# Clustered attention on one core: scores computed once and probabilities turned by TensorE, in place of scores computed twice

### What does this kernel compute?

```python
q_assign = np.argmax(np.einsum('bhsd,hcd->bhsc', q_n, c_n), axis=-1)
k_assign = np.argmax(np.einsum('bhsd,hcd->bhsc', k_n, c_n), axis=-1)
mask = q_assign[:, :, :, None] == k_assign[:, :, None, :]
scores = scale * np.matmul(q, k.transpose(0, 1, 3, 2))
scores = np.where(mask, scores, -1000000000.0)
scores = scores - np.max(scores, axis=-1, keepdims=True)
attn = np.exp(scores)
attn = attn / (np.sum(attn, axis=-1, keepdims=True) + 1e-09)
return np.matmul(attn, v).astype(np.float32)
```

### Which lines change?

Scores are computed once, with queries on the partitions and negated. VectorE copies them from PSUM to SBUF and takes each row's minimum in the same instruction. ScalarE takes the exponential in place and gets the row sums with it. TensorE then turns the probabilities in blocks of 128x128, three to a PSUM tile; ScalarE copies one tile and VectorE the other to SBUF. The product with the values is one fp32 matmul per half of the queries, with 64 columns of values as weights: the first half goes to partitions 0 to 63 of a PSUM bank, the second to 64 to 127. A head's probabilities are turned and used while the next head's scores are computed. The reciprocals of the sums are turned by TensorE from broadcast columns, and VectorE normalizes straight from PSUM. The splits of probabilities and values, the second scores, the way through DRAM, the correction for queries without keys and the sums of values are gone; GpSimd copies the rounded queries in ScalarE's place. The core of the diff:

```diff
+        probs = [sbuf(f"probs{e}", [P, NT, S]) for e in range(2)]
+        probs_t = [sbuf(f"probs_t{x}", [P, HALF]) for x in range(4)]
+        low = [sbuf(f"low{e}", [P, NT]) for e in range(2)]
+        sums = [sbuf(f"sums{e}", [P, NT]) for e in range(2)]
+        sums_eps = sbuf("sums_eps", [P, NT])
+        recip = [sbuf(f"recip{e}", [P, NT]) for e in range(2)]
+        recip_rows = [sbuf(f"recip_rows{e}", [P, S]) for e in range(2)]
...
+        pt = [psum(f"probs_turned_ps{x}", [P, 512])[:, 0:HALF] for x in range(2)]
+        o_ps = [psum(f"output_ps{e}", [P, 512])[:, 0:HALF] for e in range(2)]
...
+        WORK = {(0, 1): ("L", 0), (0, 5): ("R", 0), (0, 7): ("X", 0), (0, 9): ("X", 1),
+                (1, 3): ("X", 2), (1, 5): ("R", 0), (1, 7): ("X", 3)}
+        START = [("X", x, 0) for x in range(4)] + [("L", 0, 0)] + [("X", x, 1) for x in range(4)] \
+            + [("S", t, 0) for t in range(NT)]
...
+            def copy_q(p, b, e):
+                pool.wait_ge(act_parts, 4 * p + 2 * e + 1)
+                own_instruction()
+                pool.tensor_copy(q2[b][e][0:D, :], q1[b][e][0:D, :]).then_inc(q_copied, 1)
...
+            def weigh(n, e, t):
+                act.wait_ge(s_done, NT * n + t + 1)
+                act.activation(probs[e][:, t, :], probs[e][:, t, :], ACT.Exp, bias=low[e][:, t:t + 1], scale=-1.0,
+                               accum_out=sums[e][:, t:t + 1]).then_inc(exp_done, 1)
+
+            def block_out(n, step):
+                act.wait_ge(pt_ready, STEPS * n + step + 1)
+                if later(STEPS * n + step, 4):
+                    act.wait_ge(pv_done, NT * n + step // 2 - 1)
+                copy(probs_t[step % 4][:], pt[0]).then_inc(pt_act, 1)
+
+            def recip_out(n, e, tile):
+                act.wait_ge(recip_turned, n + 1)
                 if later(n, 2):
+                    act.wait_ge(normed, 2 * n - 2)
+                copy(two(recip_rows[e][:]), tile).then_inc(recip_copied, 1)
...
+            def clip(n, e, t, tile):
                 dve.wait_ge(scores_ready, NT * n + t + 1)
                 if later(n, 2):
+                    dve.wait_ge(pt_ready, STEPS * n - STEPS)
+                dve.tensor_scalar(two(probs[e][:, t, :]), tile, -FLOOR, None, ALU.min, ALU.min,
+                                  accum_out=low[e][:, t:t + 1]).then_inc(s_done, 1)
+
+            def block_out(n, step):
+                dve.wait_ge(pt_ready, STEPS * n + step + 1)
+                if later(STEPS * n + step, 4):
+                    dve.wait_ge(pv_done, NT * n + step // 2 - 1)
+                dve.tensor_copy(probs_t[step % 4][:], pt[1]).then_inc(pt_dve, 1)
+
+            def reciprocals(n, e):
+                dve.wait_ge(exp_done, NT * n + NT)
+                if later(n, 1):
+                    dve.wait_ge(recip_done, n)
+                dve.tensor_scalar(sums_eps[:], sums[e][:], 1e-9, None, ALU.add).then_inc(eps_added, 1)
+                dve.wait_ge(eps_added, n + 1)
+                if later(n, 2):
+                    dve.wait_ge(recip_turned, n - 1)
+                dve.reciprocal(recip[e][:], sums_eps[:]).then_inc(recip_done, 1)
+
+            def normalize(n, e, c, b, i):
+                dve.wait_ge(pv_done, NT * n + NT)
+                dve.wait_ge(recip_copied, n + 1)
+                rows, half = slice(D * e, D * e + D), slice(D * c, D * c + D)
+                if isinstance(i, int):
+                    dst = xT[rows, i, b * S + HALF * c:b * S + HALF * c + HALF]
+                else:
+                    dst = xT[rows, :, :].rearrange("p c n -> p (c n)")[:, bass.ds(i * N + b * S + HALF * c, HALF)]
+                dve.tensor_tensor(dst, o_ps[e][half, :], recip_rows[e][half, HALF * c:HALF * c + HALF], ALU.mult) \
+                    .then_inc(normed, 1)
...
+            def recip_rows_of(n, e, tile):
+                pe.wait_ge(recip_done, n + 1)
                 for t in range(NT):
+                    op = pe.transpose(tile[:, t // 3, P * (t % 3):P * (t % 3) + P],
+                                      recip[e][:, t:t + 1].broadcast_to([P, P]), identity[:])
+                op.then_inc(recip_turned, 1)
+
+            def turn_probs(n, e, step):
+                block_no, c = divmod(step, 2)
+                if block_no == 0:
+                    pe.wait_ge(exp_done, NT * n + 3 * c + 3)
+                if later(STEPS * n + step, 2):
+                    pe.wait_ge((pt_act, pt_dve)[c], NT * n + block_no)
+                for t in range(3):
+                    op = pe.transpose(pt[c][:, P * t:P * t + P],
+                                      probs[e][:, 3 * c + t, P * block_no:P * block_no + P], identity[:])
+                op.then_inc(pt_ready, 1)
+
+            def weigh_values(n, e, p, b, i, block_no):
+
+                pe.wait_ge(pt_act, NT * n + block_no + 1)
+                pe.wait_ge(pt_dve, NT * n + block_no + 1)
+                if block_no == 0:
+                    if e == 0:
+                        pe.wait_ge(v_in[b], 16 * i + 16)
+                    if later(n, 2):
+                        pe.wait_ge(normed, 2 * n - 2)
+                for c in range(2):
+                    op = mm(o_ps[e][D * c:D * c + D, :], v_raw[b][:, e, block_no, :],
+                            probs_t[(2 * block_no + c) % 4][:], block_no == 0, block_no == NT - 1)
+                op.then_inc(pv_done, 1)
...
+                    for step in range(STEPS):
+                        turn_probs(n, e, step)
+                        kind, x = work(e, step, p) or (None, 0)
+                        tile = w[u % 2]
+                        if kind:
+                            free(used[u % 2])
+                        if kind == "S":
+                            if e == 0:
+                                scores(p, b, 1, x, tile)
+                            else:
+                                scores(p + 1, nb, 0, x, tile)
+                            used[u % 2] = ("S", n + 1, x)
+                        if kind == "L":
+                            logits_of(p + 1, nb, tile)
+                            used[u % 2] = ("L", p + 1, 0)
+                        if kind == "X":
+                            turn(b, i + 1, x, tile)
+                            used[u % 2] = ("X", p + 2, x)
+                        if kind == "R":
+                            recip_rows_of(n, e, tile)
+                            used[u % 2] = ("R", n, 0)
+                        u += 1 if kind else 0
+                        if step % 2 == 1:
+                            if step >= 3:
+                                weigh_values(n, e, p, b, i, step // 2 - 1)
+                            elif e == 1:
+                                weigh_values(n - 1, 0, p, b, i, NT - 1)
+                            elif later(n, 1):
+                                weigh_values(n - 1, 1, p - 1, nb, i - 1 + b, NT - 1)
...
```

More of the change, by code:

```diff
@@ L34, in two, with attention @@
     return x.rearrange("p (a c) -> p a c", a=2)
-def attention(nc, consts, q, k, v, centroids, recip_dram, xT):
+def attention(nc, consts, q, k, v, centroids, xT):
     ctx = ExitStack()
@@ L84, in attention @@
         c_hl = sbuf("c_hl", [P, P], F32R)
-        c_l0 = sbuf("c_l0", [P, P], F32R)
+        n_hh = sbuf("n_hh", [P, P], F32R)
+        n_l0 = sbuf("n_l0", [P, P], F32R)
         pair_c1 = sbuf("pair_c1", [P, 5, P], F32R)
@@ L132, in attention @@
-        WORK = {(0, 0): [("S", 0), ("S", 1)], (0, 1): [("S", 2), ("S", 3)],
[4 rows of a table removed]
[L138 to L148, removed]
@@ new lines, in later, with work @@
+        def later(n, by):
+            return not isinstance(n, int) or n >= by
+        def work(e, step, p):
+            if step % 2 == 0:
+                return None if e == 1 and isinstance(p, int) and p == NPAIR - 1 else ("S", step // 2)
+            kind, x = WORK.get((e, step), (None, 0))
+            if kind == "L" and isinstance(p, int) and p + 1 >= NPAIR:
+                return None
+            if kind == "X" and isinstance(p, int) and p + 2 >= NPAIR:
+                return None
+            return (kind, x) if kind else None
@@ L179, in load_qk @@
                     sp.wait_ge(turned, 4 * p - 4)
-                for src, dst, done in ((q, q_dup, q_in), (k, k_dup, k_in)):
-                    for e in range(2):
-                        one = slice(2 * i + e, 2 * i + e + 1) if isinstance(i, int) else bass.ds(2 * i + e, 1)
+                for e in range(2):
+                    one = slice(2 * i + e, 2 * i + e + 1) if isinstance(i, int) else bass.ds(2 * i + e, 1)
+                    for src, dst, done in ((q, q_dup, q_in), (k, k_dup, k_in)):
                         tokens = src[b, one].rearrange("h (p t) d -> p (h t) d", p=P)
                         for side in range(2):
-                            sp.dma_start(dst[b][:, NT * e:NT * e + NT, side, :], tokens).then_inc(done[b], 16)
+                            sp.dma_start(dst[b][:, NT * e:NT * e + NT, side, :], tokens).then_inc(done[b][e], 16)
```

(245 more changed lines are left out.)

337 lines of the change are left out of this document (56 added, 281 removed), and 4 rows, old and new, of the table WORK.

### Where does the old version spend its time?

How to read it: one execution, slowest core, us unless ns; L and a number is a source line. 1 busy time by engine, 2 the same in 40 slices (tenths; PEclk the granted TensorE clock), 3 DMA queues, 4 the chain that set the end, 5 groups by cost and what they waited for, 6 DMA issues and landing times. The chain is left out here.

```text
span 980.3 us, 11925 instructions
## 1 busy us (share of the span) xinstructions
PE 875.7 (89%) x3873; PEld 672.5 (69%) x3874; DVE 484.0 (49%) x735; ACT 387.7 (40%) x524; POOL 132.1 (13%) x221
## 2 busy tenths in 40 slices
PE   4699898989989898399999999999469999999996
PEld 3588888878879797288888888887434444444443
DVE  4678788878878777666444343333510101101010
ACT  2477678676867666344342233222001111111111
POOL 6101122111311102100000000000011121211211
PEclk9799999989999899699999999999569999999998
DMA  8030303031210000232110001000696865101010
GB/s 211 16 81 1 97 1 98 19 80 37 60 32 0 17 1 17 88 128 86 44 43 1 1 1 43 0 0 29 226 335 236 318 225 186 43 21 43 26 32 16
DMA packets 82661, 72.04 MB, mean 73 GB/s; under 512 B 53695, under 2 KB 63935, under 8 KB 82626
## 3 DMA queue, kind: packets, MB, share of 16 engines
q1 hardware_dynamic: 79906, 63.72, 20.5%
q0 software_dynamic: 2720, 7.87, 2.4%
HBM read 65.19 MB, written 7.39 MB: 74 GB/s over the span
## 5 line engine op out<-in xcount | busy, mean ns | idle before, releaser
L1333 DVE COPY h_t<-ht_ps 128x512 f32<-128x512 f32 x32 | 22.0, 687 | 213.3 <-PE ht_ps L1385 213.3
L1394 PE MATMUL y_ps<-weights,h_t 128*128 x256 | 114.1, 598 | 2.1 <-issue 2.1
L1376 PE MATMUL h_ps<-weights,xg_t 128*128 x256 | 114.2, 599 | 1.0 <-DVE xg_t L1324 1.0
L560 DVE TENSOR_TENSOR probs_lo<-probs,probs_hi 128x768 fp32r<-128x768 f32 x96 | 98.9, 1038 | 18.2 <-ACT probs_hi L326 17.1
L888 ACT ACTIVATE act_f<-act_f,scale_bias 128x512 f32<-128x512 f32 x48 | 39.2, 816 | 165.4 <-DVE act_f L943 165.4
L400 ACT ACTIVATE probs<-scores_turned_ps 128x768 f32<-128x768 f32 x96 | 77.6, 808 | 64.6 <-PE scores_turned_ps L619 64.2
L522 DVE TENSOR_REDUCE row_max<-work_ps 128x1 f32<-128x768 f32 x96 | 89.1, 951 | 20.9 <-PE work_ps L619 20.4
L619 PE MATMUL work_ps<-k,q 128*128 128x384 f32 (+1 forms) x384 | 87.1, 364 | 11.8 <-ACT k L346 7.0
L1376 PEld LDWEIGHTS h_ps<-weights,xg_t 128*128 128x128 f32 x256 | 49.2, 193 | 63.1 <-issue 63.1
L971 PE MATMUL h_ps<-x_hi,w_hi 128*128 128x512 f32 x192 | 76.8, 400 | 15.9 <-DVE w_lo L902 15.9
L619 PE MATMUL scores_turned_ps<-q,k 128*128 128x384 f32 x384 | 87.0, 349 | 2.3 <-ACT q L326 1.5
(11 more groups left out here) (192 smaller groups left out, 1291.9 us busy)
## 6 DMA issues: line engine op xcount, KB each, us to landing
weights<-in_moe_w_dram SPq DMA_DIRECT2D x16, 2048.0 KB, 10.8
q_dup<-in_q_dram SPq DMA_DIRECT2D x32, 192.0 KB, 3.4
k_dup<-in_k_dram SPq DMA_DIRECT2D x32, 192.0 KB, 3.6
w_stage<-in_moe_w_in_dram SPq DMA_DIRECT2D x16, 256.0 KB, 2.6
w_stage<-in_moe_w_out_dram SPq DMA_DIRECT2D x16, 256.0 KB, 2.9
v_raw<-in_v_dram SPq DMA_DIRECT2D x8, 384.0 KB, 3.8
x_rows<-x SPq DMA_DIRECT2D x12, 256.0 KB, 2.3
recip_all<-recip_rows SPq DMA_DIRECT2D x14, 192.0 KB, 3.3
```

Of the source, the lines that this page charges most:

```text
L560: dve.tensor_tensor(probs_lo[j % 3][:], probs[j % 2][:], probs_hi[j % 3][:], ALU.subtract) \
L1333: dve.tensor_copy(h_t[half][:], ht_ps[half][:]).then_inc(ht_copied, 1)
L1376: op = pe.matmul(h_ps[half][:], xg_t[x][:, a, :], weights[:, bass.ds(base + F2 * a + 512 * half, 512)], start=a == 0, stop=a == KD - 1)
L1394: op = pe.matmul(y_ps[x][:], h_t[f // 4][:, f % 4, :], weights[:, bass.ds(base + W1 + DM * f, DM)], start=f == 0, stop=f == KF - 1)
```

### How fast was the old version?

| what | before |
|---|---|
| median of 3 runs (lowest to highest) | 975.45 us (972.46 to 982.36) |
| span of the profiled execution | 980.3 us |
| TensorE busy in it | 875.7 us (89%) |
| VectorE busy | 484.0 us (49%) |
| ScalarE busy | 387.7 us (40%) |
| GpSimd busy | 132.1 us (13%) |

### What was predicted before the run?

The prediction took TensorE's work plus its waits to set the attention loop: a head falls from 22.4 to 20.4 us, fourteen full heads save 28 us, the tail 8, together 36, giving 938 us (890 to 965).

### Did it help?

Slower: a run takes 0.73% more time than it did.

The median went from 977.35 us (20 runs, 970.19 to 982.85) to 983.53 us (20 runs, 979.61 to 987.64): a ratio of 1.0073, 95% interval 1.0055 to 1.0091. The kernel became slower by 0.7%. The profiled execution of the kernel before took 982.36 us, 5.0 over its median, and that of the kernel after 981.58 us, 2.0 under its own, so the two traces are nearly equally long although the medians are not.

What follows compares the result with a forecast made beforehand.

Steps and rivals of the forecast that it cites:

- the wait: Attention loop: with probabilities a whole head ahead of their product, TensorE should wait about 1 us a head instead of 3.7.
- the sum: TensorE's own work per head in the attention loop: 18.7 us before, 19.4 us after, 0.7 us more.
- The price of the product: Attention loop, product with values: 12 fp32 products of 384 columns, about 0.334 us per two-pass product, 8.0 us a head.
- overlap of the two 64-column halves: Products in different array columns overlap: up to 4 us a head more saved, about 890 us; chance four in ten.
- the tail: End of attention, last output copy to last normalization: 9.7 us before, about 1.5 afterwards, saving 8 us.
- The way to the slower side that was named: Single buffers make TensorE wait 0.8 us in each of 96 blocks: head 24.2 us, about 993 us; no chance of its own.

### Why was the prediction wrong?

The forecast was 938 us (890 to 965); the kernel took 983.53 us, 0.7% more than before. To end within 1% of before had been given 9 chances in 100.

**Main cause.** The change made TensorE's work shorter, but put the small steps that prepare the next pair of heads where TensorE must wait for them. In each pair it stood still for 9.3 us, before it was 4.3, and its mean granted clock over the loop fell from 0.97 to 0.90. A head in the loop thus took 24.6 us (49.1 a pair) where the forecast had 20.4: of the 4.2 us between them 3.7 are standing still. A run with the same instructions, in which the cluster steps on VectorE follow closer on each other and sooner on the logits, and the four mask writes stand where ScalarE waits anyway, took 924.6 us: 58.9 us less than the kernel as it was changed and 5.3% less than before. Standing still came to 3.5 us a pair there, the clock to 0.97 and a head to 20.2 us.

**The step that failed** is the wait: "TensorE should wait about 1 us a head instead of 3.7". It waited 4.7 us a head. The step was argued from the probabilities, which are indeed a whole head ahead of their product. But the next pair's scores also need the mask rows, which let a query see only keys of its own cluster, and these hang on a chain from engine to engine: logits on TensorE, seven VectorE steps of which one was done per loop step, an exponential and two mask writes of 0.84 us on ScalarE. It ended 4.5 us after TensorE was ready for the scores, in every pair. Two more waits, 2.2 us a pair for a tile that new queries are taken out of and 2.0 us for the logits, and a small one of 0.7 us, come from places in the order too; with the first they make the 9.3 us. What was read from the trace of before as 3.7 us of waits a head was also too much: TensorE stood still for 2.2 us a head there and was busy for 20.5 us, not 18.7, so even without new waits there was less to win than the sum said.

**The clock was not in the sum.** TensorE ran at half its clock, 1.2 GHz, after the 4.4 us without work, and about 3.3 us were lost on the way back to 2.4 GHz (an estimate from the granted clock of 0.50 for 3.7 us and 0.59 for 3.5 us). With 36 transposes whose result nobody uses put into that wait the kernel took 971.95 us, 11.6 us less, and the four matmuls behind it took 0.97 us in place of 1.62. The Trainium skill (TensorE: Matmul & The Clock Gate, "What's actually happening") calls the low clock the default that activity releases; this trace agrees, at 0.50 behind the wait.

**The price of the product was too high.** It was priced at 1.34 us a block, four passes one after the other, with overlap of the two 64-column halves left as four chances in ten. They did overlap: 0.80 us a block, and 1.43 us with both halves put into the same 64 columns, a kernel that took 1006.46 us. So TensorE's work did not grow by 0.7 us a head, as the sum had it. At the same mean clock, 0.97, it was busy for 36.9 us a pair in the reordered run and for 41.0 us in the kernel before. By itself this error would have let the kernel come out faster than forecast, and it hid part of the other one: in the changed loop TensorE was busy for 19.9 us a head at a clock of 0.90, close to the 19.4 us of the sum only because the product, 3.2 us a head cheaper, is made up for by the lower clock and by other work that took longer than its price, as it had in the kernel before. That is luck, and so is the closeness of 20.2 us in the reordered run to the 20.4 us forecast. The Trainium skill (TensorEngine Tiling (Array Packing), "Key Properties") says that different tiles of the array can work in parallel; these two numbers agree.

**What was right:** the tail. From 9.7 us between the last output's copy and the last normalization it went to a normalization of 1.14 us right behind the last product, where 1.5 us had been forecast. Outside the five pairs the kernel gained 19.5 us in all; what makes up the rest of it has not been taken apart.

**The way to the slower side that was named** was another one: a wait of 0.8 us in each block for the buffers between turning, copying and product. None of the four waits of the changed loop (for the mask rows, for the logits and two for new queries) is of this kind. The kernel became slower by steps that happen once in a pair of heads.

**What stays open:** both profiled executions end attention within 0.6 us of each other, at 401.0 and 401.6 us, while the medians of 20 runs differ by 6.2 us. The runs of the kernel before spread over 12.7 us; over 20 further runs of it the time tends to be shorter where the granted clock of the whole run is higher (971.66 us at 0.963, 981.76 us at 0.952). There is only one trace of that kernel, so nothing here shows which part of it differs.

### What carries over to other kernels?

When a rewrite takes work from every engine, draw the longest chain of small steps that crosses engines once per round, and count where each link stands in the order of its engine: here VectorE and ScalarE, busy for little more than half of the loop (57% and 51%), made TensorE stand still for a fifth of it. Test it by moving steps without changing them; a wait that comes back on another line after one move does not prove that the engine is full (three orders of the same instructions took 962.71, 945.40 and 924.60 us). Count a wait on TensorE together with the slow stretch behind it, where the trace shows one: here 4.4 us without work cost about 3.3 us more.

### What had not been expected of the hardware

- Two fp32 products of 384 columns with 64-column weights take 0.80 us when they go to different 64-column halves of the array and of the PSUM partitions, and 1.43 us when they go to the same half.
- The granted clock fell not only behind the wait of 4.4 us: in a run with the first mask written earlier a stretch of 3.7 us at 0.55, near the lower level of 1.2 GHz, followed a wait of 2.0 us, and in the run with 36 transposes put into the long wait 3.7 us at 0.56 followed the next one, of 2.45 us. In the kernel after, a wait of 2.0 us at 245.6 us was followed by four matmuls in 0.98 us, at full clock.
